# Gate loads split by kind on one queue, first scores and weight splits issued in another order

## The chip, the cores and the metric

The kernel runs on one core of a Trainium2 chip. The metric is device time in microseconds (us) of one execution, from launch to end. TensorE (PE in the profile) multiplies, VectorE (DVE), ScalarE (ACT) and GpSimd (POOL) do elementwise work, and SyncE (SP) issues DMAs.
## What is computed

Three stages follow each other on 1536 tokens (2 batches of 768): a gated linear attention with exponential input and forget gates and a running maximum (8 heads of width 40, so 320 features), a dense layer pair with `h - tanh(h)` between (320 to 2048 to 320), and four expert layer pairs with ReLU, weighted per token (320 to 1024 to 320 each).

```python
for t in range(S):                                   # attention, for all batches and heads
    m_new = np.maximum(f_gate[:, :, t] + m, i_gate[:, :, t])
    f_stab, i_stab = np.exp(f_gate[:, :, t] + m - m_new), np.exp(i_gate[:, :, t] - m_new)
    m = m_new
    C = f_stab[...] * C + i_stab[...] * einsum('bhd,bhe->bhde', vt, kt)
    n = f_stab[...] * n + i_stab[...] * kt
    y[:, :, t] = sigmoid(o_gate) * (C @ qt) / np.maximum(np.abs(n . qt), 1.0)
h = x @ w_in;  g = h - np.tanh(h);  x = g @ w_out    # dense pair
for e in range(E):                                   # experts
    out += p[:, e:e + 1] * (np.maximum(x @ w1[e], 0.0) @ w2[e])
```

## The kernel before, in words

The attention is cut into chunks of 128 tokens, 6 per batch and 12 in all, numbered so that the two batches alternate. Chunks 0 and 1, the first of each batch, come first and by a path of their own (`first_exponents`, `first_exps`, `intra`, `first_rows`). The other ten are woven into the steps of the dense pair (`phase(m)`, `attention(n, k)`).

The dense pair has 64 steps: four token groups of 2, 3, 3 and 4 chunks, 16 weight tiles each. The experts follow with 96 steps of 512 tokens. A step m has an upward part `up(m)` on TensorE, then tanh or ReLU, a copy (`g_hi`, ScalarE) and a rest (`g_lo`, VectorE), then a downward part `down(m)` on TensorE. TensorE runs `up(m)` and then `down(m-1)`. Step 0 needs chunks 0 and 1 of the attention, so the stretch from the start to step 0 is a chain over all engines. Multiplications of the layers are made precise by splitting both factors into a high part and a rest, so that a product takes three multiplications (the last third of the features takes two).

Weights come in pieces of two tiles (704 KB each, 8 pieces for the dense pair and 16 for the experts). A piece lands in `w_raw` (three buffers). ScalarE copies its high part to `w_all` in two instructions, `split_high` (L622, 128x1088: the upward half and the first downward tile) and `split_rest` (L629, 128x320). GpSimd then makes the rest, `split_low`, in three instructions: L529 (128x768, the upward half, `low_part` counts it), L534 (128x512) and L537 (128x128, `w_ready` counts it). `up(2j)` waits for L529 of piece j, `down(2j)` for its L537. Before the change GpSimd's L529 waits for both of ScalarE's instructions (`whi_ready`). Between pieces 1 and 2 GpSimd masks a tile of chunk 2 (`cut_z`, L554).

The way to step 0 goes like this. The gates land in `gt` (part of `g_tmp`); VectorE sums the forget gates along the chunk (L773, `cum`), subtracts from the input gates (L775, `gr`), takes the running maximum (L777, `top`). ScalarE and VectorE and GpSimd split `gr` and `top` into high part and rest, stacked in the rows of `g_both` and `t_both` (L672, L674, L781, L513). From these TensorE makes the exponents of chunks 0 and 1 (`first_exponents`, L1136 and L1141; q is 0 for even and 1 for odd heads). TensorE also multiplies queries and keys (`scores`, L1050), ScalarE takes the exponentials (L633), VectorE multiplies both (L795, `p_done`), and TensorE multiplies with the values (`intra`, L1064). VectorE normalises (L826 to L841, `y_ready`), TensorE transposes (`turn`, `turn_parts`), ScalarE and VectorE split the result into `x_hi` and `x_lo`. Meanwhile VectorE finds each chunk's maximum (`z_rows`, `zr`), ScalarE takes two more exponentials from it (L684, L686, `weigh_done`), and TensorE transposes those (`weigh_columns`, L1152). `keep_warm` is filler: matmuls of zeros that nobody reads; four of them stand between `weigh_columns` and `turn_parts(1)`.

SP issues the loads in the order of its program: half of the gates (rows of batch 0; ScalarE issues the other half on its own queue, L351), the features of chunks 0 and 1 (L366, four DMAs of 40 rows), their values (L372), weight piece 0 (L391), their keys (L375, needed only in step 1 by `new_state`), then, when `zr` is ready, its store (L401), pieces 1 and 2, and the loads for chunk 2, of which the first (L380) waits until that store has landed.

## Time and profile before

| | us |
|---|---|
| median of 3 runs | 586.99 (586.58 to 594.65) |
| the profiled execution's own time | 586.62 |
| its span | 584.8 |
| TensorE busy | 579.3 (99% of the span) |
| weight loads of TensorE busy | 528.3 (90%) |
| VectorE, ScalarE, GpSimd busy | 225.0, 200.4, 124.4 |
| granted TensorE clock | 1.00 of full speed |

The span is the profile's time from the first to the last instruction; 1.82 us of the execution lie around it. Rows of the timeline give the start, the duration, the engine, the line, and in brackets how long the engine sat idle before and what ended that.

### The profile page before, as it was taken

What the parts mean: (1) busy time and instruction counts of PE and PEld (TensorE: products, weight loads), DVE (VectorE), ACT (ScalarE), POOL (GpSimd) and SP (SyncE); (2) the same over time, 40 slices, a digit from 0 to 9 for tenths busy, and PEclk for the clock granted to TensorE, in tenths of its full rate; (3) what the DMA queues carried; (4) which work ended last, traced back from release to release, by engine and by line L of the source; (5) the groups of instructions that cost most, each with busy time, mean ns of one, the idle gap of its engine ahead of it and who ended that gap; (6) DMA issues with size and microseconds to landing.
All of it is one profiled execution on the core that took longest, in us unless ns stands there. A gap on an engine that the chain in (4) does not pass through costs nothing.

```text
span 584.8 us, 8951 instructions
## 1 busy us (share of the span) xinstructions
PE 579.3 (99%) x3658; PEld 528.3 (90%) x3658; DVE 225.0 (38%) x453; ACT 200.4 (34%) x398; POOL 124.4 (21%) x97
## 2 busy tenths in 40 slices
PE   8999999999999999999999999999999999999997
PEld 7899999999998888899999999999999999999997
DVE  7567655565555333423131313131313232322222
ACT  5775645565544555511123211123211111111111
POOL 4868323333200444400004400004300000000000
PEclk9999999999999999999999999999999999999999
DMA  7977545653210122300002200001000000001011
GB/s 277 330 265 271 205 133 165 173 165 99 52 39 1 54 99 101 112 33 1 0 1 99 100 1 0 1 1 49 2 1 1 1 0 1 1 0 46 1 45 46
DMA packets 35542, 43.44 MB, mean 74 GB/s; under 512 B 18710, under 2 KB 28174, under 8 KB 35502
## 3 DMA queue, kind: packets, MB, share of 16 engines
q1 hardware_dynamic: 35400, 42.82, 22.6%
q8 instruction: 29, 0.48, 0.3%
q14 instruction: 11, 0.09, 0.1%
q10 hardware_dynamic: 102, 0.05, 0.0%
HBM read 38.46 MB, written 4.40 MB: 73 GB/s over the span
## 4 chain that ended last, share of the span: by engine, by line
PE 96%; DMA 1%; POOL 1%; ACT 1%; SPq 1%; issue 0%; DVE 0%; DVEq 0%; POOLq 0%
PE bank L1237 11%; PE bank L1238 11%; PE bank L1239 11%; PE bank L1293 10%; PE bank L1292 10%; PE bank L1291 9%; PE bank L1240 6%; PE bank L1241 6%; PE bank L1263 4%; PE bank L1264 4%; PE bank L1265 4%; PE bank L1050 2%; PE bank L1271 2%; PE bank L1272 2%; PE bank L1093 1%; DMA w_raw<-in_w 1%
## 5 line engine op out<-in xcount | busy, mean ns | idle before, releaser
L1026 DVE SCALAR_TENSOR_TENSOR g_lo<-bank,g_hi 128x512 fp32r<-128x512 f32 x96 | 66.4, 692 | 253.4 <-ACT g_hi L748 253.4
L748 ACT ACTIVATE g_hi<-bank 128x512 fp32r<-128x512 f32 x96 | 57.5, 599 | 269.8 <-PE bank L1241 269.7
L1293 PE MATMUL bank<-w_all,g_lo 128*128 128x320 f32 x384 | 118.7, 309 | 0.0
L1237 PE MATMUL bank<-x_hi,w_all 128*128 128x512 f32 (+2 forms) x318 | 118.1, 372 | 0.4 <-POOL w_all L529 0.4
L1292 PE MATMUL bank<-w_all,g_hi 128*128 128x320 f32 x384 | 118.5, 309 | 0.0
L1238 PE MATMUL bank<-x_lo,w_all 128*128 128x512 f32 (+2 forms) x318 | 118.2, 372 | 0.0
L1291 PE MATMUL bank<-w_all,g_hi 128*128 128x320 f32 x384 | 118.2, 308 | 0.0
L1239 PE MATMUL bank<-x_hi,w_all 128*128 128x512 f32 (+2 forms) x318 | 117.0, 368 | 0.0
L540 POOL TENSOR_TENSOR w_all<-w_raw,w_all 128x1408 fp32r<-128x1408 f32 x16 | 51.7, 3233 | 192.4 <-ACT w_all L624 192.4
L1291 PEld LDWEIGHTS bank<-w_all,g_hi 128*128 128x128 f32 x384 | 72.1, 188 | 3.7
L1292 PEld LDWEIGHTS bank<-w_all,g_hi 128*128 128x128 f32 x384 | 72.1, 188 | 3.7
L1293 PEld LDWEIGHTS bank<-w_all,g_lo 128*128 128x128 f32 x384 | 72.1, 188 | 0.0
L1239 PEld LDWEIGHTS bank<-x_hi,w_all 128*128 128x128 f32 x318 | 59.9, 188 | 9.6
L1237 PEld LDWEIGHTS bank<-x_hi,w_all 128*128 128x128 f32 x318 | 59.8, 188 | 6.6 <-POOL w_all L529 0.6
L1238 PEld LDWEIGHTS bank<-x_lo,w_all 128*128 128x128 f32 x318 | 59.8, 188 | 5.2
L991 DVE TENSOR_TENSOR bank<-bank,g_tmp 128x384 f32<-128x384 f32 (+2 forms) x64 | 36.0, 563 | 65.4 <-ACT g_tmp L717 65.3
L1240 PE MATMUL bank<-x_hi,w_all 128*128 128x512 f32 (+2 forms) x160 | 58.9, 368 | 0.0
L1241 PE MATMUL bank<-x_hi,w_all 128*128 128x512 f32 (+2 forms) x160 | 58.8, 368 | 0.0
L717 ACT ACTIVATE g_tmp<-bank 128x384 f32<-128x384 f32 (+2 forms) x64 | 31.3, 490 | 62.1 <-PE bank L1241 62.0
L1263 PE MATMUL bank<-g_hi,w_all 128*128 128x384 f32 (+2 forms) x128 | 45.5, 355 | 0.3 <-DVE g_lo L1005 0.3
L1005 DVE TENSOR_TENSOR g_lo<-bank,g_hi 128x384 fp32r<-128x384 f32 (+2 forms) x64 | 35.7, 558 | 23.6 <-ACT g_hi L738 22.9
L1264 PE MATMUL bank<-g_lo,w_all 128*128 128x384 f32 (+2 forms) x128 | 42.9, 335 | 0.0
(152 smaller groups left out, 644.1 us busy)
## 6 DMA issues: line engine op xcount, KB each, us to landing
w_raw<-in_w SPq DMA_DIRECT2D x24, 704.0 KB, 4.1
zb<-z SPq DMA_DIRECT2D x10, 512.0 KB, 4.2
feat<-in_feat SPq DMA_DIRECT2D x10, 512.0 KB, 5.2
tok<-in_tok SPq DMA_DIRECT2D x10, 484.0 KB, 5.2
out<-arena SPq DMA_DIRECT2D x12, 160.0 KB, 1.9
spare<-xg SPq DMA_DIRECT2D x7, 256.0 KB, 2.7
fb<-f SPq DMA_DIRECT2D x14, 80.0 KB
xg<-feat SPq DMA_DIRECT2D x14, 80.0 KB
```

Of the source, the lines that this page charges most:

```text
L748: A(g_hi[:, b, 0:N], h_ps[b][:, 0:N], ACT.Relu).then_inc(ghi_ready, 1)
L1026: V.scalar_tensor_tensor(g_lo[:, b, 0:N], h_ps[b][:, 0:N], 0.0, g_hi[:, b, 0:N].bitcast(F32), ALU.max, ALU.subtract).then_inc(g_ready, 1)
L1237: mm(h, up_part(m, 0, k), x_hi[:, k, c], start=k == 0, stop=False)
L1238: mm(h, up_part(m, 0, k), x_lo[:, k, c], start=False, stop=False)
L1239: mm(h, up_part(m, 1, k), x_hi[:, k, c], start=False, stop=False)
L1240: mm(h, up_part(m, 0, 2), x_hi[:, 2, c], start=False, stop=False)
L1241: mm(h, up_part(m, 1, 2), x_hi[:, 2, c], start=False, stop=True).then_inc(h_ready, 1)
L1263: mm(out, high_w, high_g, start=first, stop=False)
L1264: mm(out, high_w, low_g, start=False, stop=False)
L1291: mm(out, g_hi[:, b, t], high_w, start=first, stop=False)
L1292: mm(out, g_hi[:, b, t], low_w, start=False, stop=False)
L1293: last = mm(out, g_lo[:, b, t], high_w, start=False, stop=stop)
```

## The change

The gates are loaded in four DMAs, all on SP's queue: the forget gates of batch 0 and 1, counted by `forget_in`, then the input gates of both, counted by `input_in`. VectorE's first scan waits for the forget gates alone. On SP weight piece 1 now follows piece 0, then the store of `zr`, then the keys, then piece 2. On TensorE the exponents of the even heads stand ahead of the scores of chunk 0, and those of the odd heads behind; ScalarE takes the exponentials in that order (both chunks' even heads first), and VectorE's waits are counted to match. On ScalarE `gate(1)` and the first of the two weights move ahead of the split of piece 0; `split_high(1)` moves ahead of the copies of chunk 1's transposed parts and `split_rest(1)` from the middle of step 0 to right behind them. For the 8 pieces of the dense pair GpSimd's L529 waits for `split_high` alone (`whi_up`), its L534 for `split_rest`.

```diff
-        def load_gates(eng, b, count):
-            eng.dma_start(gt[64 * b:64 * b + count * HEADS, :, :],
-                          bass.AP(gates_d.tensor, RB * b * 2 * SEQ, [[CH, count], [2 * SEQ, HEADS], [SEQ, 2], [1, CH]]))\
-               .then_inc(gates_in, 16)
+        def load_gates(eng, g, landed):
+            for b, count in enumerate((CPB + 2, CPB)):
+                eng.dma_start(gt[64 * b:64 * b + count * HEADS, g, :],
+                              bass.AP(gates_d.tensor, (RB * b * 2 + g) * SEQ, [[CH, count], [2 * SEQ, HEADS], [1, CH]]))\
+                   .then_inc(landed, 16)
...
-            load_gates(sp, 0, CPB + 2)
+            load_gates(sp, 0, forget_in)
+            load_gates(sp, 1, input_in)
...
             load_piece(0)
+            load_piece(1)
+            sp.wait_ge(z_rows, 1)
+            sp.dma_start(z_d, zr).then_inc(z_out, 16)
             for n in range(BATCH):
                 load_first_keys(n)
-            sp.wait_ge(z_rows, 1)
-            sp.dma_start(z_d, zr).then_inc(z_out, 16)
-            load_piece(1)
             load_piece(2)
...
-                pool.wait_ge(whi_ready, k + 1)
                 w, raw = w_all[:, k % WARM, :], w_raw[:, k % RING, :]
                 if k < WARM:
+                    pool.wait_ge(whi_up, k + 1)
                     G.tensor_tensor(w[:, LOW_UP:LOW_UP + DN0], raw[:, 0:DN0], w[:, 0:DN0].bitcast(F32),
                                     ALU.subtract).then_inc(low_part, 1)
                     pool.wait_ge(low_part, 2 * k + 1)
+                    pool.wait_ge(whi_ready, k + 1)
...
-                    A(w[:, 0:DN0 + D], raw[:, 0:DN0 + D], ACT.Copy)
+                    A(w[:, 0:DN0 + D], raw[:, 0:DN0 + D], ACT.Copy).then_inc(whi_up, 1)
...
-            load_gates(act, 1, CPB)
...
             first_exps(0, 0, bank[0])
+            first_exps(1, 0, a_ps)
             first_exps(0, 1, bank[1])
-            first_exps(1, 0, a_ps)
             first_exps(1, 1, b_ps)
             gate(0)
-            split_high(0)
             gate(1)
-            split_rest(0)
             act.wait_ge(z_rows, 1)
             A(weigh[:, 0, :], gr, ACT.Exp, bias=zr[:, CH - 1:CH]).then_inc(weigh_done, 1)
+            split_high(0)
+            split_rest(0)
             act.wait_ge(cols_ready, 1)
             A(weigh[:, 1, :], zr, ACT.Exp, bias=cols).then_inc(weigh_done, 1)
             act.wait_ge(decay_ready, 1)
             A(beta, decay[:, 0:ROWS], ACT.Exp).then_inc(beta_ready, 1)
             x_high(0, c_ps)
+            split_high(1)
             for k in range(3):
                 act.wait_ge(part_t, k + 1) if k < 2 else act.wait_ge(t_ready, BATCH)
                 A(x_hi[:, k, CH:2 * CH], parts[k][:, 0:P], ACT.Copy, scale=0.5)\
                     .then_inc(part_hi if k < 2 else xhi_done, 1)
-            split_high(1)
+            split_rest(1)
...
-                        split_rest(1)
...
-            dve.wait_ge(gates_in, 16 * BATCH)
+            dve.wait_ge(forget_in, 16 * BATCH)
             chain.wait()
             chain.done(V.tensor_tensor_scan(cum, zero, gt[:, 0, :], 0.0, ALU.add, ALU.add))
+            dve.wait_ge(input_in, 16 * BATCH)
...
-            scores(0, up_ps[0:2])
             pe.wait_ge(picks_ready, 2)
             pe.wait_ge(both_ready, 2)
             pe.wait_ge(other_ready, 2)
-            first_exponents(first_banks)
+            first_exponents(first_banks, 0)
+            scores(0, up_ps[0:2])
+            first_exponents(first_banks, 1)
```

What stands in a row now and what stood there before is listed for three places. The lines of the changed kernel are 4 to 7 higher than those of the kernel before.

On SP's queue, from the start of the program up to the load of weight piece 2 (`w_raw<-in_w`), before:

```order
L351 DMA g_tmp<-in_gates 64x2x128
L366 DMA feat<-in_feat 40x1024 x4
L372 DMA tok<-in_tok 128x648 x2
L391 DMA w_raw<-in_w 128x1408
L375 DMA tok<-in_tok 128x320 x2
L401 DMA z<-g_tmp 112x128 [waits z_rows]
L391 DMA w_raw<-in_w 128x1408 x2
```

And after the change:

```order
L355 DMA g_tmp<-in_gates 64x1x128
L355 DMA g_tmp<-in_gates 48x1x128
L355 DMA g_tmp<-in_gates 64x1x128
L355 DMA g_tmp<-in_gates 48x1x128
L371 DMA feat<-in_feat 40x1024 x4
L377 DMA tok<-in_tok 128x648 x2
L396 DMA w_raw<-in_w 128x1408 x2
L405 DMA z<-g_tmp 112x128 [waits z_rows]
L380 DMA tok<-in_tok 128x320 x2
L396 DMA w_raw<-in_w 128x1408
```

Four gate DMAs stand ahead of the features where one stood, and piece 1 has passed the keys and the store of `zr`.

On TensorE, between the transposes of the gate rows (`ident,g_tmp`) and the first multiplications with values (`tok,arena`), before:

```order
L1168 MATMUL bank<-ident,g_tmp 128x112 x2
L1050 MATMUL bank<-feat 128x128 x8
L1136 MATMUL bank<-x_lo 128x512 x2
L1141 MATMUL bank<-x_lo 128x128 x8
L1136 MATMUL bank<-x_lo 128x512 x2
L1141 MATMUL bank<-x_lo 128x128 x8
L1050 MATMUL bank<-feat 128x128 x8
L1064 MATMUL bank<-tok,arena 128x82 x4
```

And after:

```order
L1173 MATMUL bank<-ident,g_tmp 128x112 x2
L1141 MATMUL bank<-x_lo 128x512 x2
L1146 MATMUL bank<-x_lo 128x128 x8
L1057 MATMUL bank<-feat 128x128 x8
L1141 MATMUL bank<-x_lo 128x512 x2
L1146 MATMUL bank<-x_lo 128x128 x8
L1057 MATMUL bank<-feat 128x128 x8
L1071 MATMUL bank<-tok,arena 128x82 x4
```

The scores of chunk 0 (the first `feat` row) have moved behind the exponents of the even heads.

On ScalarE, from the split of piece 0 to the tanh of step 0 (`g_tmp<-bank`); `tok<-tok` is `gate`, the rows into `tails` are the two weights and those into `x_hi` the transposed outputs of chunks 0 and 1. Before:

```order
L622 ACTIVATE w_all<-w_raw 128x1088 [waits raw_in0]
L651 ACTIVATE tok<-tok 128x320 [waits tok_in1]
L629 ACTIVATE w_all<-w_raw 128x320
L684 ACTIVATE tails<-g_tmp 112x128 [waits z_rows]
L686 ACTIVATE tails<-g_tmp,tails 112x128 [waits cols_ready]
L688 ACTIVATE arena<-tails 128x112 [waits decay_ready]
L655 ACTIVATE x_hi<-bank 128x3x128 [waits t_ready]
L692 ACTIVATE x_hi<-bank 128x128 [waits part_t] x2
L692 ACTIVATE x_hi<-bank 128x128 [waits t_ready]
L622 ACTIVATE w_all<-w_raw 128x1088 [waits raw_in1]
L717 ACTIVATE g_tmp<-bank 128x256 [waits h_ready]
```

And after:

```order
L658 ACTIVATE tok<-tok 128x320 [waits tok_in1]
L688 ACTIVATE tails<-g_tmp 112x128 [waits z_rows]
L629 ACTIVATE w_all<-w_raw 128x1088 [waits raw_in0]
L636 ACTIVATE w_all<-w_raw 128x320
L692 ACTIVATE tails<-g_tmp,tails 112x128 [waits cols_ready]
L694 ACTIVATE arena<-tails 128x112 [waits decay_ready]
L662 ACTIVATE x_hi<-bank 128x3x128 [waits t_ready]
L629 ACTIVATE w_all<-w_raw 128x1088 [waits raw_in1]
L699 ACTIVATE x_hi<-bank 128x128 [waits part_t] x2
L699 ACTIVATE x_hi<-bank 128x128 [waits t_ready]
L636 ACTIVATE w_all<-w_raw 128x320
```

The split of piece 1 stands ahead of the copies of chunk 1's parts, with its second half right behind them; before, the second half came after the tanh of step 0.

## Rows read from the trace of the kernel before

**Rows 1.** The page: span, busy time by engine, and the chain by engine.
```profile
span 584.8 us, 8951 instructions
PE 579.3 (99%) x3658; PEld 528.3 (90%) x3658; DVE 225.0 (38%) x453; ACT 200.4 (34%) x398; POOL 124.4 (21%) x97
PE 96%; DMA 1%; POOL 1%; ACT 1%; SPq 1%; issue 0%; DVE 0%; DVEq 0%; POOLq 0%
```

**Rows 2.** Waits of TensorE, whole span: us in total, times, longest.
```profile
PE bank L1125 <- DVE g_hi L762: 1.5, 1, 1.5
PE bank L1237 <- POOL w_all L529: 0.4, 1, 0.4
PE bank L1263 <- DVE g_lo L1005: 0.3, 1, 0.3
```

**Rows 3.** Timeline, TensorE's wait for piece 2 and GpSimd's work ahead of it.
```profile
24.77 0.39 PE L1237 MATMUL bank<-x_hi,w_all 128*128 128x256 f32 x1 [0.43 <-POOL w_all L529]
...
13.00 1.83 POOL L529 TENSOR_TENSOR w_all<-w_raw,w_all 128x768 fp32r<-128x768 f32 x1 [4.09 <-ACT w_all L629]
...
18.13 1.83 POOL L529 TENSOR_TENSOR w_all<-w_raw,w_all 128x768 fp32r<-128x768 f32 x1 [1.40 <-ACT w_all L629]
...
21.83 1.09 POOL L554 TENSOR_SCALAR_AFFINE_SELECT zb<-zb 128x1024 f32<-128x1024 f32 x1
22.89 1.82 POOL L529 TENSOR_TENSOR w_all<-w_raw,w_all 128x768 fp32r<-128x768 f32 x1
```

**Rows 4.** Timeline of ScalarE, its splits and the work between them.
```profile
11.09 1.11 ACT L622 ACTIVATE w_all<-w_raw 128x1088 fp32r<-128x1088 f32 x1 [0.94 <-DMA w_raw<-in_w]
...
13.11 0.39 ACT L686 ACTIVATE tails<-g_tmp,tails 112x128 f32<-112x128 f32 x1
...
15.15 0.62 ACT L692 ACTIVATE x_hi<-bank 128x128 fp32r<-128x128 f32 x3 [1.09 <-PE bank L1118]
15.65 1.12 ACT L622 ACTIVATE w_all<-w_raw 128x1088 fp32r<-128x1088 f32 x1
...
17.60 0.46 ACT L629 ACTIVATE w_all<-w_raw 128x320 fp32r<-128x320 f32 x1
```

**Rows 5.** Timeline of the start: gate loads (SPq, ACTq), features, who uses them.
```profile
0.73 0.83 SPq L351 DMA_DIRECT2D g_tmp<-in_gates  x1
1.62 1.68 SPq L366 DMA_DIRECT2D feat<-in_feat  x4
...
0.73 1.63 ACTq L351 DMA_DIRECT2D g_tmp<-in_gates  x1
...
3.79 0.42 DVE L773 TENSOR_TENSOR_SCAN g_tmp<-g_tmp 112x128 f32<-112x128 f32 x1 [1.43 <-DMA g_tmp<-in_gates]
4.25 0.29 DVE L775 TENSOR_TENSOR g_tmp<-g_tmp 112x128 f32<-112x128 f32 x1
...
5.04 1.05 POOL L513 TENSOR_TENSOR x_lo<-g_tmp,x_lo 32x128 fp32r<-32x128 f32 x2 [0.98 <-ACT x_lo L672]
```

**Rows 6.** Timeline of TensorE up to step 0, and VectorE's last row of chunk 1.
```profile
5.74 1.16 PE L1050 MATMUL bank<-feat 40*128 40x128 f32 x16 [0.22 <-DMA feat<-in_feat]
6.66 0.47 PE L1136 MATMUL bank<-x_lo 64*128 64x512 f32 x2
...
8.02 1.11 PE L1050 MATMUL bank<-feat 40*128 40x128 f32 x16
9.11 3.74 PE L1064 MATMUL bank<-tok,arena 128*128 128x82 f32 x32
...
13.83 1.18 PE L1125 MATMUL bank<-g_hi 128*128 128x512 f32 x4
14.85 0.38 PE L1118 MATMUL bank<-ident,spare 128*128 128x128 f32 x2
...
14.06 0.49 DVE L841 SCALAR_TENSOR_TENSOR spare<-tok,bank 128x320 f32<-128x320 f32 x1
```

**Rows 7.** Stretch 4 to 5 us: busy PE, PEld, DVE, ACT, POOL, clock, DMA share, GB/s.
```profile
4.00:5.00 1.00, 1.00 (x3) 0.42 (x2) 0.93 (x3) 0.51 (x3) 0.05 (x1) 1.00 0.57 207
```

More of the change, by code:

```diff
@@ L185, in e_acc @@
             return bank[2 + k % 6]
-        gates_in = sem("gates_in")
+        forget_in = sem("forget_in")
+        input_in = sem("input_in")
         probs_in = sem("probs_in")
@@ L248, in mlstm_mlp_experts @@
         xlo_done = sem("xlo_done")
+        whi_up = sem("whi_up")
         whi_ready = sem("whi_ready")
@@ L539, in split_low @@
                 else:
+                    pool.wait_ge(whi_ready, k + 1)
                     G.tensor_tensor(w[:, PIECE:2 * PIECE], raw, w[:, 0:PIECE].bitcast(F32),
@@ L792, in scores @@
                 dve.wait_ge(s_ready, n + 1)
-                dve.wait_ge(exp_done, 2 * n + q + 1)
+                dve.wait_ge(exp_done, (n + 2 * q if n < BATCH else 2 * n + q) + 1)
                 after(dve, sums_ready, n - 1)
@@ L1125, in keep_warm, with first_exponents @@
                     mm(bank_[:, :], g_hi[:, 0, 0:P], g_hi[:, 0, :], start=True, stop=True)
-            def first_exponents(banks):
+            def first_exponents(banks, q):
                 def half(n):
                     return slice(64 * n, 64 * (n + 1))
-                for q in range(2):
+                for n in range(BATCH):
+                    mm(banks[n][q][:, :], g_both[half(n), :],
+                       spread(picks[half(n), row0(n) + q:row0(n) + HEADS:2], CH), start=False, stop=False)
+                for j in range(QUAD):
                     for n in range(BATCH):
-                        mm(banks[n][q][:, :], g_both[half(n), :],
-                           spread(picks[half(n), row0(n) + q:row0(n) + HEADS:2], CH), start=False, stop=False)
-                    for j in range(QUAD):
-                        for n in range(BATCH):
-                            row = row0(n) + 2 * j + q
-                            last = mm(banks[n][q][:, j * CH:(j + 1) * CH],
-                                      minus[half(n), row:row + 1].to_broadcast([64, P]), t_both[half(n), :],
-                                      start=False, stop=j == QUAD - 1)
-                            if j == QUAD - 1:
-                                last.then_inc(e_ready, 1)
+                        row = row0(n) + 2 * j + q
+                        last = mm(banks[n][q][:, j * CH:(j + 1) * CH],
+                                  minus[half(n), row:row + 1].to_broadcast([64, P]), t_both[half(n), :],
+                                  start=False, stop=j == QUAD - 1)
+                        if j == QUAD - 1:
+                            last.then_inc(e_ready, 1)
             def weigh_columns():
```

## Prediction

> **What bounds the kernel now.** I read the page first. TensorE is busy 579.3 of 584.8 us, and the chain that ended last runs 96% through it [rows 1], so a change of order elsewhere counts only by what it does to TensorE's waits. The view of TensorE's waits over the whole span is therefore next. The reader is to see how short it is: 1.5 us before anything can start, 0.4 us for GpSimd's part of a weight piece, 0.3 us for VectorE's `g_lo` [rows 2], and 0.2 us for the features of chunk 0 [rows 6]. The last of them ends at 24.77 us [rows 3]. Behind that point TensorE finds its work ready until the end, so a start that is x us earlier ends x us earlier, and nothing that the change does after 25 us can give or take anything while that holds. All that counts is when `up(4)` starts, at 24.77 us, and the timeline up to there is the third view. It also shows work on TensorE that is no wait in that list and still not useful: four fillers from 13.83 to 14.85 us, behind which `turn_parts(1)` starts [rows 6].
>
> The whole stretch at stake is 25 of 587 us, and the waits in it that can be removed add up to less than 1 us. A measurement of this kernel can tell about 2%, or 11.7 us, from no change. So the verdict hardly depends on what follows; the number does.
>
> **The gates.** Before, SP's issue took 0.83 us and ScalarE's 1.63, and the scan started at 3.79, when the last had landed: 2.23 us after SP's issue ended (1.56) and 1.43 after ScalarE's (2.36) [rows 5]. Now there are four issues on SP of about half the rows. The bounds of one issue are 0.42 us (the four of the features take 1.68) and 0.83 us (the old one, with twice the rows) [rows 5]. I take 0.42, because the rows per DMA, 64 and 48 runs of 512 B, are nearer to the features' 40 than to the old 128. The forget pair is then issued by 1.57 us and lands 1.43 to 2.23 us later, at 3.0 to 3.8; the input pair is issued by 2.41 and lands at 3.84 to 4.64. The subtraction that needs both (L775, at 4.25 before) starts between 3.84 and 4.64. I take 4.15, 0.1 us earlier, and keep 0.4 either way for the range. ScalarE's freed queue buys nothing: its first work that matters waits for L775.
>
> **What the gates push back.** The features are issued from 0.73 + 4 x 0.42 = 2.41 plus a little, say 2.45, instead of 1.62: 0.8 us later. With them everything behind on SP's queue moves by 0.8, above all weight piece 0, at which ScalarE starts at 11.09 as soon as it lands [rows 4]. Is the delay passed on in full? Between 4 and 5 us the DMA engines are busy only 0.57 of the time on average [rows 7], which looks like slack to absorb a late start. If slack took it all, piece 0 would land at 11.1 still, if none, at 11.9. I take 11.9, because a share of about one half is also what full queues on half of the engines give, and the features use few rows.
>
> The Trainium skill, "DMA: Bandwidth & Descriptors", section "Why a DMA increments its semaphore by 16 and not by 1", says that a transfer uses the largest number of engines up to 16 that divides its slowest dimension; 40 rows would then go over 8 engines, and the shares of 0.57 agree. By this rule the eight engines have no slack and piece 0 lands 0.8 us later; by the mean share alone it would land up to 0.8 us earlier than that.
>
> **The order on TensorE.** Before, the scores of chunk 0 ran from 5.74 to 6.66, while GpSimd was still making the rests that the exponents need (ready at 5.04 + 1.05 = 6.09) [rows 5, 6]. Now the exponents come first, at about 6.0, and the scores lose that cover. From there the same work follows: half of the exponents (half of 8.02 - 6.66, 0.68), scores of chunk 0 (0.92), the other half (0.68), scores of chunk 1 (9.11 - 8.02 = 1.09), 3.37 in all, so the multiplications with the values start at 9.37 instead of 9.11, 0.26 us later. The features, 5.74 + 0.8 = 6.54, are in time for 6.68. In return the first exponentials exist earlier, but the row L1064 shows 32 records in 3.74 us without a gap [rows 6]: it waited for no product, so this buys nothing. VectorE's last row of chunk 1 ends 0.26 later, at 14.81 instead of 14.55.
>
> **The order on ScalarE.** Piece 0 lands at 11.9. Then come 1.11 us for `split_high(0)` and, as L629's slot, some 0.36, so that the second weight (L686) starts at 13.37 instead of 13.11 and ends at 13.76 instead of 13.50 [rows 4]. `weigh_columns` and the four fillers took TensorE from 13.50 to 14.85 [rows 6], 1.35 us, now to 15.11. This is later than 14.81, so the fillers' end decides as before, and `turn_parts(1)` starts 0.26 us later. `split_high(1)` now stands ahead of the copies of its parts. It can start at about 14.3, behind the weights (13.37 + 0.39, a third exponential and `x_high(0)`), and with 1.12 us ends at 15.4; the parts were taken 0.30 us after TensorE's start (15.15 - 14.85) and would be now at 15.41. It fits with nothing to spare. Piece 1 has by then been queued ahead of the keys and landed. The keys are wanted in step 1, more than 2 us after the latest landing that I can work out, and I cost their move at nothing; if that cover were gone, the wait would fall on `new_state(0)`.
>
> In step 0 ScalarE's second half of piece 1 (17.60, 0.46 us) no longer stands between the tanh and `g_hi`. Of TensorE's wait for `g_lo` (0.3) this can return at most that wait; I take 0.13, so that step 0's downward part starts 0.26 - 0.13 = 0.13 us later than before.
>
> **GpSimd.** Its first part of piece 0 starts when `split_high(0)` ends, 11.9 + 1.11 = 13.0, where it started before (13.00): what it gains by waiting for one instruction alone, the later landing takes back. Piece 1 is where time is won. Before, GpSimd stood idle 1.40 us for ScalarE and started at 18.13; now the split is done at 15.9 at the latest, and GpSimd goes on without a pause. A piece takes 21.83 - 18.13 = 3.70 us and the mask 1.06 [rows 3]. So piece 1 starts at 13.0 + 3.7 = 16.7, the mask at 20.4, piece 2 at 21.5, and its L529 ends at 23.3 instead of 24.7. TensorE wants it at 24.77 - 0.43 = 24.34, so the wait of 0.43 us goes, with 1.0 us of cover. What is late next is nothing: the pieces behind are wanted later and their splits also move forward.
>
> **The sum.** 0.13 later at step 0, less 0.43, is -0.3 us. Against the profiled execution (586.62, a span of 584.8 with 1.82 around it) this is 586.3. The median shown, 586.99, is 0.37 above that execution and the lowest run 586.58, so the scatter between runs is as large as the gain.
>
> **The rivals.**
> - *As forecast*: between -0.1 and -0.7 us, 585.9 to 586.5. Chance 0.5.
> - *The front gets earlier too.* The DMA slack [rows 7] absorbs the late features, and the forget gates bring L775 to 3.84. Then the fillers no longer decide, and the row of chunk 1 comes up to 0.4 us earlier: -0.4 - 0.13 - 0.43 = -0.95, 585.7. Against it stand the exponents, which now run uncovered. Chance 0.15.
> - *Slower, by the load of piece 0.* Everything from `weigh_columns` on hangs on its landing. The gain is gone when `turn_parts(1)` comes 0.56 us late, that is, when piece 0 lands at 12.2 instead of 11.9, or when a gate issue costs 0.5 instead of 0.42. At 0.83, the other bound, the features start at 4.1, piece 0 lands at 13.5, and the sum is 1.86 - 0.56 = +1.3: 587.9. For it speaks that the only row of a gate issue on SP is 0.83; against it that it had twice the rows. Chance 0.27.
> - *TensorE's clock.* The granted clock is 1.00 from the start [rows 7]. TensorE ended its transposes at 5.52 (5.74 less 0.22) and now waits some 0.5 us for the exponents, longer if the gates are late. Would the clock fall to 1.2 GHz there, the 3.4 us of work up to 9.4 would take twice that: +3.1, 589.7. The wait of 0.43 at 24.3 did not lower it. Chance 0.03.
> - *Nothing moves*, since the wait at 24.77 was not GpSimd's but something that came with it: 586.6 to 586.8. Chance 0.05.
>
> **How the numbers follow.** The likeliest case gives 586.3. The range goes from 585.4 (the second case, less the scatter of a few tenths) to 587.8 (nearly the end of the third). All cases lie within 2%: 0.98, and 0.01 on either side for what I have not seen.
>
> **What would show it.** Right: in the list of TensorE's waits L1243 for GpSimd's L534 is missing; GpSimd's three pieces and the mask follow each other without idle time from 13.0 on; ScalarE's first split starts near 11.9; the features' issue starts near 2.45. Wrong: a gate issue of 0.6 us or more; a wait of ScalarE for piece 1 ahead of `x_hi`; a `g_lo` wait above 0.5; a wait of TensorE anywhere after 25 us.

## The result: slower, outside the range

The changed kernel takes 594.52 us as the median of 20 runs, against 587.27 us for the kernel before in 20 runs beside it: a ratio of 1.0078, 95% interval 1.0045 to 1.011. The forecast was 586.3, with a range that ended at 587.8. The time moved the other way than forecast and out of the range, though within the 2% to which the prediction gave 0.98. The ratios in this document compare all runs with all runs, so where runs fall in two groups they tell mostly how the runs are shared between them.

The single times tell more than the medians. They fall in two groups, 7 to 8 us apart. Every kernel here but one (the one with late fillers) has its runs in the lower, in the upper or in both.

| | lower group | upper group |
|---|---|---|
| before, 20 runs | 12 runs, 586.6 to 587.3 | 8 runs, 594.3 to 596.1 |
| changed | none | 19 runs, 593.1 to 595.8 |

(One run of the changed kernel, 642.28 us at a granted clock of 0.854, is a disturbed one and is left out.) Of the three runs shown ahead of the prediction, 594.65 was one of the upper group. The change did not make every run slower; it took the lower group away.

The page of the changed kernel, profiled at 594.57 us (compare [rows 1]):

```profile
span 592.8 us, 8962 instructions
...
PE 586.6 (99%) x3658; PEld 535.7 (90%) x3658; DVE 225.7 (38%) x453; ACT 200.5 (34%) x398; POOL 124.3 (21%) x97
...
PE 97%; DVE 1%; issue 0%; SPq 0%; DMA 0%; ACT 0%; POOL 0%; DVEq 0%; POOLq 0%
```

The span is 8.0 us longer and TensorE is busy 7.3 us longer, with the same 3658 records. So most of the time is not waited away: the same matmuls take longer. The list of TensorE's waits (us in total, times, longest; compare [rows 2]) confirms it:

```profile
PE bank L1132 <- DVE g_hi L768: 1.5, 1, 1.5
PE bank L1173 <- DVE g_tmp L784: 1.0, 1, 1.0
PE bank L1141 <- POOL x_lo L518: 0.5, 1, 0.5
PE bank L1269 <- DVE g_lo L1012: 0.2, 1, 0.2
```

The wait for GpSimd's part of piece 2 is gone, as forecast. Two waits are new, both before 7.3 us: 1.0 us ahead of the transposes of the gate rows and 0.5 us ahead of the exponents. The timeline shows where they come from. SP's queue and VectorE (compare [rows 5]):

```profile
0.74 3.12 SPq L355 DMA_DIRECT2D g_tmp<-in_gates  x4
3.90 1.59 SPq L371 DMA_DIRECT2D feat<-in_feat  x4
```
```profile
3.91 0.43 DVE L779 TENSOR_TENSOR_SCAN g_tmp<-g_tmp 112x128 f32<-112x128 f32 x1 [1.55 <-DMA g_tmp<-in_gates]
5.31 0.29 DVE L782 TENSOR_TENSOR g_tmp<-g_tmp 112x128 f32<-112x128 f32 x1 [0.97 <-DMA g_tmp<-in_gates]
```

Four issues take 3.12 us, 0.78 each. The forget gates come no earlier (3.91, before 3.79), the input gates' user starts at 5.31 instead of 4.25, and the features are issued at 3.90 instead of 1.62. TensorE from there to step 0 (compare [rows 6]):

```profile
6.21 0.61 PE L1173 MATMUL bank<-ident,g_tmp 112*128 112x112 f32 x2 [0.98 <-DVE g_tmp L784]
7.30 0.80 PE L1141 MATMUL bank<-x_lo 64*128 64x512 f32 x2 [0.48 <-POOL x_lo L518]
...
8.61 2.04 PE L1057 MATMUL bank<-feat 40*128 40x128 f32 x16
...
13.57 7.05 PE L1071 MATMUL bank<-tok,arena 128*128 128x82 f32 x32
...
21.75 2.05 PE L1132 MATMUL bank<-g_hi 128*128 128x512 f32 x4
23.60 0.63 PE L1125 MATMUL bank<-ident,spare 128*128 128x128 f32 x2
...
24.55 0.28 PE L1234 MATMUL bank<-x_hi,w_all 128*128 128x256 f32 x1
```

The 32 records of the value product take 7.05 us, where they took 3.74. The four fillers take 2.05 where they took 1.18. Every row from 6.21 to about 24 is at the lower of TensorE's two levels, 1.2 and 2.4 GHz. In the chain of the same profile (start, duration, what) the four fillers of 512 columns take 1.73 us, 0.43 each, which is 512 columns at 1.2 GHz. L1126 at 24.23 takes 0.14, between the 0.21 and the 0.11 of such a transpose at the two levels, so the rise is there; the filler behind is at the upper level:

```profile
22.07 1.73 PE bank L1132 x4
...
24.23 0.14 PE bank L1126
...
24.48 0.23 PE bank L1132
```

The kernel before had its rise much earlier. Its profile is of the lower group:

```profile
2.90 1.91 PE L1162 MATMUL bank<-x_lo 128*128 128x512 f32 x4
4.61 0.63 PE L1125 MATMUL bank<-g_hi 128*128 128x512 f32 x1
5.14 0.38 PE L1168 MATMUL bank<-ident,g_tmp 112*128 112x112 f32 x2
```

The four matmuls at 2.90 and the filler at 4.61 are at the lower level (1.71 us from 2.90 to the next start, 0.43 each), and the transposes at 5.14 take 0.38, where they take 0.61 in the changed kernel. So the clock rose near 5 us, behind the filler. The changed kernel runs the same work up to there and has no rise.

The clock column of the stretches does not show this. It reads 1.00 (the column before the DMA share) over a stretch in which every matmul takes about twice its time:

```profile
10.00:15.00 5.00, 5.00 (x40) 4.71 (x37) 2.67 (x4) 3.17 (x7) 0.00 (x1) 1.00 1.00 378
```

Step 0 starts at 24.55 us instead of 15.57, 8.98 later. `up(4)` starts at 32.81, 8.04 later than before: the new order of the splits wins 0.94 back between the two. The span is 8.0 longer, so nothing is lost or won behind `up(4)`.

```profile
15.57 0.35 PE L1228 MATMUL bank<-x_hi,w_all 128*128 128x256 f32 x1
```
```profile
32.81 0.28 PE L1243 MATMUL bank<-x_hi,w_all 128*128 128x256 f32 x1
```

### The profile page after: what moved, and what is told of

The parts are those of the page before. It is cut to its first block, busy times and chain, and to the rows that moved or that the text cites. A ratio compares the mean times of both kernels' runs of the same rounds, so it can differ in the third digit from the quotient of the medians.

```text
span 592.8 us, 8962 instructions
## 1 busy us (share of the span) xinstructions
PE 586.6 (99%) x3658; PEld 535.7 (90%) x3658; DVE 225.7 (38%) x453; ACT 200.5 (34%) x398; POOL 124.3 (21%) x97
## 4 chain that ended last, share of the span: by engine, by line
PE 97%; DVE 1%; issue 0%; SPq 0%; DMA 0%; ACT 0%; POOL 0%; DVEq 0%; POOLq 0%
PE bank L1244 11%; PE bank L1243 11%; PE bank L1245 11%; PE bank L1299 9%; PE bank L1298 9%; PE bank L1297 9%; PE bank L1246 6%; PE bank L1247 5%; PE bank L1269 4%; PE bank L1270 4%; PE bank L1271 4%; PE bank L1057 2%; PE bank L1071 2%; PE bank L1277 2%; PE bank L1278 2%; PE bank L1100 1%
```

## The experiments

The theory after this reading has two halves. The four issues make the input gates late; and the idle time that this leaves on TensorE ahead of its first real work keeps the clock at 1.2 GHz until step 0. The rivals: that it is the new order of exponents and scores that leaves TensorE idle, that the late chain costs the time by itself, and that fillers cost as much as they save. In the table at the end of this section all times stand side by side.

**The gates alone.** In the kernel before, only the loads of the gates and VectorE's waits are changed as in the diff.

```diff
-            load_gates(sp, 0, CPB + 2)
+            load_gates(sp, 0, forget_in)
+            load_gates(sp, 1, input_in)
...
-            load_gates(act, 1, CPB)
```

> The kernel before with the four gate loads on SP's queue alone; orders on TensorE, ScalarE, GpSimd and of the pieces as before. Gate theory (the input gates come 1.06 us later by four issues of 0.78 us, TensorE stands idle before its clock has risen and then runs the first chunks at 1.2 GHz): about 594.5 us, nearly all of the loss, with L1064's 32 records in about 7.0 us. Order theory (what leaves TensorE idle is that the exponents go ahead of the scores): the clock rises as before, 587.5 to 588.0, L1064 in about 3.7 us.

Measured: 595.94 us, 594.47 to 596.23 in 6 runs, no run in the lower group; ratio 1.0134 (1.0096 to 1.0173). TensorE's rows:

```profile
2.90 1.74 PE L1166 MATMUL bank<-x_lo 128*128 128x512 f32 x4
...
6.19 0.38 PE L1172 MATMUL bank<-ident,g_tmp 112*128 112x112 f32 x2 [1.32 <-DVE g_tmp L781]
7.69 2.08 PE L1054 MATMUL bank<-feat 40*128 40x128 f32 x16 [1.12 <-DMA feat<-in_feat]
...
13.96 7.05 PE L1068 MATMUL bank<-tok,arena 128*128 128x82 f32 x32
```

The gate loads carry the whole loss and more. Here the clock had even risen, and earlier than before: the four matmuls at 2.90 take 1.74 us where they took 1.91, and the two transposes take 0.38 us, where at the low level they take 0.61. It fell again at the end of the wait of 1.12 us for the late features, and here the clock column shows it (0.50, the column before the DMA share). The next rise came at about 24.8 us:

```profile
8.00:24.00 16.00, 16.00 (x96) 15.07 (x95) 7.19 (x20) 5.50 (x12) 4.42 (x5) 0.50 0.98 370
```

So there are two roads to the same loss: the clock does not rise until just before step 0, or it rises early and falls again while TensorE waits. In these two profiles the column tells them apart: it reads 1.00 where the low level is the one that the run began with, and 0.50 where the clock had fallen. This run's mean granted clock is 0.986, and the one of the changed kernel's profile 1.00. By this sign 7 of the changed kernel's 19 runs took the second road (means of 0.986 to 0.989), and 4 of the 6 here. Of the 37 upper runs of the kernel before in the later sessions only 3 did.

**All but the gates.** The changed kernel with the two gate DMAs of before, on two queues.

```diff
-            load_gates(sp, 0, forget_in)
-            load_gates(sp, 1, input_in)
+            load_gates(sp, 0, CPB + 2)
...
+            load_gates(act, 1, CPB)
```

> The changed kernel with the gate loads of before (one DMA on SP, one on ScalarE's queue), all else as changed. Gate theory: the clock rises near 5 us as in the profile of before, 586.2 to 586.6. Order theory: the exponents are uncovered here too, 593 to 595.

Measured: 10 runs at 585.85 to 586.20, 2 at 593.65 and 594.10; median 586.07, ratio 0.9969 (0.9927 to 1.0011). The lower group's median, 586.0, is 0.9 us below that of the kernel before beside it (586.91, 23 of 29 runs). The order theory falls: with the gates on time, the new order mostly keeps the lower group. The profile happened to catch one of the two runs above, and so shows what such a run is when no load is late:

```profile
4.61 0.63 PE L1128 MATMUL bank<-g_hi 128*128 128x512 f32 x1
5.25 0.61 PE L1169 MATMUL bank<-ident,g_tmp 112*128 112x112 f32 x2
6.34 0.80 PE L1137 MATMUL bank<-x_lo 64*128 64x512 f32 x2 [0.48 <-POOL x_lo L514]
...
12.61 7.05 PE L1067 MATMUL bank<-tok,arena 128*128 128x82 f32 x32
```

Same loads, same order, same program as in the ten runs at 586, and the value product takes 7.05 us again. So what makes an upper run is the clock, here by its late rise.

**The changed kernel with fillers.** The gates stay as late as they are.

```diff
-            keep_warm(1, bank[7])
+            keep_warm(4, bank[7])
             pe.wait_ge(ident_ready, 1)
...
             last.then_inc(ends_t, 1)
+            keep_warm(2, bank[7])
```

> The changed kernel with five more fillers: three ahead of the transposes of the gate rows, two behind them, so that TensorE is never idle for long before the exponents. Gates are as late as in the changed kernel. If the clock carries the loss: 586.9 to 587.7, L1071's 32 records in about 3.7 us. If the loss is the late chain itself (gates, features and piece 0 on SP's queue): 594.5 as before.

Measured: 587.51 us, all 12 runs at 587.18 to 588.34; ratio 0.9993 (0.9965 to 1.0022).

```profile
4.51 1.09 PE L1132 MATMUL bank<-g_hi 128*128 128x512 f32 x4
6.24 0.38 PE L1173 MATMUL bank<-ident,g_tmp 112*128 112x112 f32 x2 [0.63 <-DVE g_tmp L784]
6.38 0.71 PE L1132 MATMUL bank<-g_hi 128*128 128x512 f32 x2
...
11.20 3.77 PE L1071 MATMUL bank<-tok,arena 128*128 128x82 f32 x32
```

Five matmuls of zeros give back 7.0 us: 594.52 less 587.51, or spans of 592.8 and 585.8. The transposes still start at 6.24. So of the loss the clock is 7.0 us. What remains, 587.51 against 586.91, is 0.6 us, and it is a net: the same kernel with the gates on time has its lower group at 586.0, so the late loads, with what the fillers themselves cost, are worth 1.5 us, and the splits give 0.9 of it back. The profile says the same. `turn_parts(1)` starts 1.87 us later than before (14.85 in [rows 6]), `up(4)` at 25.82, 1.05 later:

```profile
16.72 0.44 PE L1125 MATMUL bank<-ident,spare 128*128 128x128 f32 x2
```

**The kernel before with fillers**, one more ahead of the transposes and one behind them.

```diff
-            keep_warm(1, bank[7])
+            keep_warm(2, bank[7])
...
             last.then_inc(ends_t, 1)
+            keep_warm(1, bank[7])
```

> The kernel before with two more fillers, one ahead of the transposes, one behind. Its runs fall in two groups, at 586.6 to 587.3 and at 594.2 to 596.1. If the upper group is the same late rise of the clock, it is gone or rarer, and all runs are at 586.6 to 587.5. If the upper group has another cause, about four runs in ten stay at 594 to 596.

Measured: all 12 runs at 586.63 to 587.74, median 587.22, where 6 of the 29 runs of before beside them were at 594.4 to 595.4. This points to the same cause for the upper group of the kernel before, but 6 of 29 against none of 12 does not prove it, and no upper run of that kernel was profiled. The fillers cost about 0.3 us in the lower group (587.22 against 586.91).

**The kernel before with one filler less**, the other direction.

```diff
-            keep_warm(1, bank[7])
             pe.wait_ge(ident_ready, 1)
```

> The kernel before without the one filler that stands ahead of the transposes of the gate rows (0.43 us at the low clock). No load, order or wait changes. Clock theory: the stretch that raises the clock is a filler shorter, and all or nearly all runs are in the upper group, 593.5 to 595.5. If work of TensorE ahead of the transposes does not matter and only the lateness of the gates does: the same split as before, most runs at 586.3 to 587.4.

Measured: 3 of 10 runs at 586.6 to 586.9, 7 at 594.1 to 594.9; of the 35 runs of before beside them 18 were in the lower group. The share moved in the expected direction, but less than expected ("all or nearly all"), and 3 of 10 against 18 of 35 is not a clear difference. The profile is of a lower run. A wait of 0.73 us ahead of the transposes did not bring the clock down in it; the rise had come early, as in the gates-alone kernel (L1162's four matmuls take 1.73 us, not 1.91):

```profile
5.36 0.38 PE L1167 MATMUL bank<-ident,g_tmp 112*128 112x112 f32 x2 [0.73 <-DVE g_tmp L777]
...
9.25 3.77 PE L1064 MATMUL bank<-tok,arena 128*128 128x82 f32 x32
```

**Fillers later.** In the changed kernel TensorE has no gap from 7.3 us on and still stays at 1.2 GHz. Is it busy with the wrong work?

```diff
             first_exponents(first_banks, 1)
+            keep_warm(8, bank[7])
             pe.wait_ge(high_ready, 1)
```

> The changed kernel with eight fillers between the exponents of the odd heads and the scores of chunk 1, where TensorE has been busy without a gap since 7.3 us and still runs at 1.2 GHz. If fillers raise the clock where scores and value products do not: the fillers cost 2 to 3.4 us, and the rest up to step 0 (scores, 7.05 us for L1071's 32 records, transposes) runs at 2.4 GHz, 5 us less: 590.5 to 592.5. If the clock stays low up to step 0 whatever runs: 594.5 + 3.4 = 598.

Measured: 592.36 us, nine of ten runs at 592.2 to 592.5, one at 590.84.

```profile
11.75 3.04 PE L1132 MATMUL bank<-g_hi 128*128 128x512 f32 x8
14.72 1.16 PE L1057 MATMUL bank<-feat 40*128 40x128 f32 x16
15.81 3.77 PE L1071 MATMUL bank<-tok,arena 128*128 128x82 f32 x32
```

Eight fillers take 3 us and leave the kernel 2.2 us faster, since everything behind them runs at the upper level (scores in 1.16 instead of 2.05, value product in 3.77 instead of 7.05). At the two levels eight of them would take 3.4 and 1.7 us, so the rise came behind about the sixth (an estimate from 0.43 and 0.22 us for one). In the changed kernel exponents, scores and value products follow each other without a gap for 14 us, and the clock does not rise over them; with the fillers among them it does. What it is in the fillers that makes the difference stays open.

**The splits alone.** The kernel before with only the edits to ScalarE's splits and GpSimd's waits. The moves of `gate(1)` and of the first weight ahead of the split of piece 0 belong to them; the diff shows the other lines.

```diff
-                pool.wait_ge(whi_ready, k + 1)
...
+                    pool.wait_ge(whi_up, k + 1)
...
             x_high(0, c_ps)
+            split_high(1)
...
-            split_high(1)
+            split_rest(1)
```

> The kernel before with the edits to ScalarE's splits and GpSimd's waits alone; gates, order on SP and TensorE as before. By the prediction's sum the GpSimd part is worth 0.43 us and the earlier g_hi up to 0.13: lower group at 586.2 to 586.5 where before has 586.3 to 587.4, TensorE's 0.4 us wait for GpSimd gone. If something else ends that wait: no difference. An upper group at about 594 stays as in before.

Measured: 7 runs at 585.54 to 586.75, 5 at 593.7 to 594.5; ratio 0.9943 (0.9888 to 0.9997). The lower group's median is 585.81, 1.04 us below that of before beside it (586.85, 15 of 29 runs), about twice what was expected.

```profile
24.00 0.28 PE L1240 MATMUL bank<-x_hi,w_all 128*128 128x256 f32 x1
```
```profile
16.23 1.84 POOL L530 TENSOR_TENSOR w_all<-w_raw,w_all 128x768 fp32r<-128x768 f32 x1
...
20.98 1.85 POOL L530 TENSOR_TENSOR w_all<-w_raw,w_all 128x768 fp32r<-128x768 f32 x1
```

`up(4)` starts at 24.00 instead of 24.77, and GpSimd reaches piece 2 at 20.98 instead of 22.89. The profiles' 0.77 us at `up(4)` is their whole difference in span (584.0 against 584.8). It is more than the wait of 0.43 in [rows 3], because a wait in that list counts from the modelled end of the matmul ahead, while a new matmul follows in the flow of them: the last of `down(2)` starts at 24.06, a next one would start 0.12 later, at 24.18, and started at 24.77. The stall was worth 0.59. The other 0.18 is won ahead of it (`up(3)` starts at 21.87 instead of 22.04). GpSimd goes through its pieces here without idle time from 12.52 on.

**The order alone.** The kernel before with only the new order of scores and exponents; ScalarE's exponentials and VectorE's counts follow it, as in the change.

```diff
-            scores(0, up_ps[0:2])
...
-            first_exponents(first_banks)
+            first_exponents(first_banks, 0)
+            scores(0, up_ps[0:2])
+            first_exponents(first_banks, 1)
```

> The kernel before with the new order of scores and exponents (TensorE, ScalarE's exponentials, VectorE's counts) alone. By the prediction's sum it costs 0.1 to 0.3 us where the clock rises in time: 586.9 to 587.3. If the longer idle ahead of the exponents matters to the clock, the upper group near 594.5 is larger than in before (6 of 29 runs); if not, it is as large.

Measured: 4 runs at 587.02 to 587.07, 8 at 593.4 to 595.1. In the lower group the order costs 0.19 us (587.04 against 586.85), by four runs; the profile is of an upper one. Whether it also makes the upper group likelier stays open: 8 of 12 here, 14 of 29 for before beside it, but 2 of 12 with the splits added in another session. Shares of the upper group vary between sessions for one and the same kernel (before: 8 of 20, 6 of 29, 14 of 29, 17 of 35), so a share from 12 runs says little.

**Old gates and fillers.** The changed kernel without its gate loads, with one filler more ahead of the transposes and two behind.

> The changed kernel with the gate loads of before (one DMA on SP, one on ScalarE's queue) and three more fillers, one ahead of the transposes of the gate rows and two behind them. Clock theory: no run near 594, all at 585.9 to 586.5, the lower group of the same kernel without the fillers (585.85 to 586.20). If fillers cost time of their own: 586.3 to 587.0. If the upper group has another cause: one run in six at 594.

Measured: 586.58 us, all 12 runs at 586.22 to 588.28; ratio 0.9916 (0.9874 to 0.9958) against all runs of before. The upper group is gone, but the fillers cost 0.6 us: the exponents start behind them at 6.85 us in the profile, and their operands, by the same distance from the scan as before (2.30 us from 3.79 to 6.09, here from 4.03), were ready near 6.3.

**Gates as plain rows.** The host lays the gates out as 112 rows of 128 for each kind, as they lie in `gt`, so that forget and input gates are one DMA each, with the same three fillers.

```diff
-            for b, count in enumerate((CPB + 2, CPB)):
-                eng.dma_start(gt[64 * b:64 * b + count * HEADS, g, :],
-                              bass.AP(gates_d.tensor, (RB * b * 2 + g) * SEQ, [[CH, count], [2 * SEQ, HEADS], [1, CH]]))\
-                   .then_inc(landed, 16)
+            eng.dma_start(gt[:, g, :], gates_d[g, :, :]).then_inc(landed, 16)
```

> The changed kernel with the gates laid out in memory as 112 rows of 128 for each kind, so that forget and input gates are one plain DMA each on SP, and the three fillers. If the issue of 0.78 us is set by the shape of the source (three dimensions) and not by the queue: two issues of about 0.35 to 0.45, features issued at 1.5 to 1.7, L775's counterpart at 3.5 to 3.9 instead of 4.25, 585.4 to 586.0. If each issue costs 0.78 whatever its shape: features at 2.4, 586.1 to 586.7.

Measured: 586.56 us, 585.74 to 586.68 in 6 runs; ratio 0.9899 (0.9835 to 0.9963).

```profile
0.73 0.87 SPq L353 DMA_DIRECT2D g_tmp<-in_gates  x2
1.64 1.48 SPq L367 DMA_DIRECT2D feat<-in_feat  x4
```
```profile
3.53 0.29 DVE L778 TENSOR_TENSOR g_tmp<-g_tmp 112x128 f32<-112x128 f32 x1 [0.54 <-DMA g_tmp<-in_gates]
```

An issue takes 0.43 us instead of 0.78, although each carries 112 runs of 512 B instead of 64 or 48. So it was not the number of rows that made the gate issues dear, and the edit changed little else than the shape of the source. Shape is not all that counts in general: the issues of the keys (`tok`, 128x320) took 0.67 us each before and 0.85 in the changed kernel, for the same two DMAs. L775's counterpart starts at 3.53 instead of 4.25. How much of this is the loading by kind and how much the plain rows is not separated; no run loads both kinds in one plain DMA. The time does not show it, since the three fillers hold the exponents back to 6.84.

**Gates as plain rows, without added fillers and with one.** The second has one filler behind the transposes.

> The changed kernel with the gates laid out as 112 rows of 128 for each kind (two issues of 0.43 us on SP), without added fillers. L778 can start near 3.5 as with the fillers, the rests of the exponents' operands are ready near 5.4 and the exponents follow the transposes (end 5.4 to 5.5) at once. Clock theory: TensorE has no gap of 0.5 us ahead of the exponents, the lower group is 585.2 to 585.7 and holds most runs. If the exponents' work counts as little as the scores' does for the clock, part of the runs is still at 593 to 594.

Measured: 8 runs at 585.17 to 585.93, 4 at 592.3 to 593.6. The profile is of the upper group; from its first matmul at 1.45 us to the value product TensorE has no wait of 0.2 us or more, and yet the clock stays low:

```profile
5.03 0.57 PE L1169 MATMUL bank<-ident,g_tmp 112*128 112x112 f32 x2
5.54 0.79 PE L1137 MATMUL bank<-x_lo 64*128 64x512 f32 x2
...
11.81 7.05 PE L1067 MATMUL bank<-tok,arena 128*128 128x82 f32 x32
```

So the second half of the theory is too narrow: idle time ahead of the exponents is not needed for a run of the upper group. The lower group is at 585.5, 0.5 us below that of the changed kernel with the old gate loads.

> As the run before, with one filler behind the transposes of the gate rows. It costs 0.2 to 0.4 us if it delays the exponents and takes away the upper group if a filler's length more is what the clock wants: all runs at 585.4 to 586.0. If the clock wants more than that: some runs stay at 593 to 594.

Measured: all 12 runs at 585.28 to 587.20, median 585.75; ratio 0.9917 (0.9873 to 0.9961) against all runs of before, 1.1 us below its lower group (586.89).

```profile
5.28 0.78 PE L1128 MATMUL bank<-g_hi 128*128 128x512 f32 x1
5.99 0.56 PE L1137 MATMUL bank<-x_lo 64*128 64x512 f32 x2
...
9.37 3.77 PE L1067 MATMUL bank<-tok,arena 128*128 128x82 f32 x32
```

This is the version that beats both: it keeps the gain of the splits, makes the gate issues cheap, and with one filler more all twelve runs stay out of the upper group. Against 4 of 12 without it this alone is thin. Taken together, the five kernels with added fillers ahead of or right behind the transposes had no upper run in 54, and the kernel before 45 in 113.

| kernel | lower group, median | upper group, median |
|---|---|---|
| before (four sessions, 113 runs) | 68 runs, 586.85 to 586.91 | 45 runs, 594.6 to 594.8 |
| changed | 0 | 19 of 20, 594.5 |
| gates alone | 0 | 6, 595.9 |
| all but the gates | 10, 586.0 | 2, 593.9 |
| splits alone | 7, 585.8 | 5, 593.9 |
| order alone | 4, 587.0 | 8, 595.0 |
| changed, five fillers | 12, 587.5 | 0 |
| changed, eight late fillers | 0 | none; all 10 at 592.4 |
| all but the gates, three fillers | 12, 586.6 | 0 |
| before, two fillers more | 12, 587.2 | 0 |
| before, one filler less | 3, 586.7 | 7, 594.5 |
| plain row gates, three fillers | 6, 586.6 | 0 |
| plain row gates | 8, 585.5 | 4, 592.9 |
| plain row gates, one filler | 12, 585.75 | 0 |

## Why the prediction was wrong, by its own steps

**That only `up(4)` counts, and nothing behind 25 us.** Right: `up(4)` is 8.04 us later and the span 8.0 longer.

**The gates: 0.42 us per issue.** This step failed first. The prediction chose between 0.42 and 0.83 by the number of rows, and the issue of half the rows took 0.78, near the other bound. Plain rows took 0.43 with more of them. The number of rows was the wrong measure; the old gate load and the new ones share a source of several dimensions, and that row of [rows 5] was the nearest one. The prediction's own sign of being wrong, a gate issue of 0.6 us or more, is this one. L775's counterpart came 1.06 us later, not 0.1 earlier. The latency from the last issue's end to the user's start was 1.45 us, as taken (1.43).

**The features 0.8 us later.** They were 2.28 us later, from the same term. Apart from the clock the third rival, which took 0.83 per issue and had a chance of 0.27, describes what came. It put the features at 4.1, piece 0 at 13.5 and `turn_parts(1)` 1.86 us late; the changed kernel with fillers has 3.89, 13.52 and 1.87. Its sum of +1.3 came out as +1.0 between the profiles and +0.6 between the lower groups, since the splits gave back 0.9 and not 0.56.

**The clock.** This step failed in size and in chance, and carries 7.0 of the 8.0 us. The mechanism stood there as a rival: idle time ahead of the exponents, work at 1.2 GHz. Four things in it were wrong. It let the clock be up from the start and asked whether it would fall; in the kernel before it was low until about 5 us, and in the profiled run of the changed kernel it did not rise until 24.2. Its evidence was the granted clock of 1.00 in [rows 7], and over that very stretch the filler at 4.61 runs at half rate; what tells the level is the duration of a row of known columns. Its price of 3.1 us let the low level end at 9.4 us, with the scores; nothing said why it should, and it lasted to about 24, since the work between, gapless for 14 us, brought no rise. And its chance of 0.03 ignored one run in three: 594.65 us lay 7.7 us above the median, which is the price of the mechanism. Of the kernel before only 12 of 20 runs are in the lower group, so a change that moves TensorE's first work by 1 us had to be weighed for it first.

**When the clock rises.** The Trainium skill, "TensorE: Matmul & The Clock Gate", Part 1, "What's actually happening", says that the hardware watches how busy TensorE has been and that its watching runs freely, so that the moment of the rise depends on where it stands when the kernel starts. The runs agree: all but the gates gave ten runs near 586.0 and two near 593.9 from one program, and the profile of one of the two has its gates on time (4.36 us) and its value product at 7.05 us. So does the moment of the rise: the same four matmuls at 2.90 us, behind the same work, take 1.91 us in most profiles and 1.74, 1.78 and 1.73 in those of the gates alone, of the changed kernel with five fillers and of the kernel before with one filler less, so there the clock rose before 4.6 us already. It follows for a kernel like this that an order of the code sets the odds of a run and not its outcome. The odds can still be near one end (no lower run in 19 of the changed kernel, no upper one in 12 with five fillers), and they were the term that the forecast lacked.

**DMA slack.** In the changed kernel with fillers the features were issued 2.27 us later and piece 0 reached ScalarE at 13.52 instead of 11.09, 2.43 later. The delay is passed on in full, as taken, and the mean share of 0.57 was no slack. How many engines the features used no run shows.

**The order on TensorE, +0.26 us.** Measured alone +0.19, by four runs of the lower group. Right as far as they tell.

**The splits and GpSimd, -0.43 and -0.13.** Right in mechanism: the wait for piece 2 is gone in the changed kernel and with the splits alone. GpSimd runs through only in the latter; in the changed kernel it is idle for 4.43 us ahead of piece 1 and 1.26 ahead of piece 2, and TensorE, itself late, does not wait for it. Small in size: -1.04 alone in the lower group, 0.77 between the profiles. Of the 0.77 the stall was 0.59 and not 0.43, as shown above; the rest is won in the steps ahead of it. The two parts add up: -1.04 and +0.19 make -0.85, and all but the gates measured -0.9.

**The sum.** Without the gate loads the change would have given 586.0 in the lower group, 0.3 below the forecast of 586.3. Measured against the lower group of before this is a gain of 0.9 us where the sum had 0.3; that the two times lie so close is in part luck, since the forecast started from one execution of 586.62 and not from the group's median of 586.91.

## What to carry to other kernels

Where a few runs are shown, ask of an outlier what mechanism has its price before putting it down to noise: a kernel with two groups of times stands on an edge, and a change near the start can push it off, as the four gate loads did. Before splitting a DMA or moving it onto another queue, find a row with the same kind of source shape, not the same size, and multiply it by the number of issues; everything behind on the queue pays it. Where TensorE starts at the low level, fillers in its first gaps can be worth far more than they cost (here 7.0 us for five). Read the level from the duration of a matmul of known columns; the clock column alone missed it in the changed kernel.

## What the runs showed that was not expected

- TensorE stays at 1.2 GHz through 14 us of gapless exponents, scores and value products (from 7.3 us on in the changed kernel), at a price of 7.0 us. With eight fillers of 512 columns among them it came up at about the sixth.
- A rise can be lost again: in the gates-alone kernel the transposes at 6.19 us took 0.38 us, and the scores behind a wait of 1.12 us ran at half rate.
- The clock column of the profile reads 1.00 over the low level that a run begins with (changed kernel, mean 1.00) and 0.50 over one that follows a fall (gates alone, mean 0.986), with the value product at 7.05 us in both. So a mean of 1.00 does not tell that the clock was up.
- Idle time is not needed for a late rise: with plain row gates TensorE had no wait of 0.2 us from 1.45 us on, and one profiled run still had its value product at 7.05 us.
- A DMA issue of 64 or 48 runs from a three-dimensional source took 0.78 us on SP, one of 112 plain rows 0.43. An issue of the same keys took 0.67 in one kernel and 0.85 in another.
